# A prelude laid out anew: order and shape of loads, staging of four weight chunks, split signals, orders of three engines

## The chip, the core and the metric

One core of a Trainium2 chip runs the whole program as one launch. Its engines are TensorE (PE in the rows; PEld is its weight load), VectorE (DVE), ScalarE (ACT), GpSimd (POOL) and SyncE (SP), which here only issues DMAs. They run their own instruction streams and meet through semaphores. The metric is the device time of one execution in microseconds (us), lower is better.

## What is computed

Attention with pooled keys and values, then two feed-forward layers, all in float32:

```python
k_p = k.reshape(B, H, Sp, 8, D).mean(axis=3)      # q, k, v: 8 batches, 8 heads, 576 positions, 64
v_p = v.reshape(B, H, Sp, 8, D).mean(axis=3)      # 72 pooled keys and values a head
scores = scale * np.matmul(q, k_p.transpose(0, 1, 3, 2))
attn = np.exp(scores - np.max(scores, axis=-1, keepdims=True))
attn = attn / (np.sum(attn, axis=-1, keepdims=True) + 1e-09)
x = np.matmul(attn, v_p)                           # to 4608 tokens x 512
h = x @ w_in1;  y = (h - np.tanh(h)) @ w_out1      # 512 -> 2048 -> 512
h = y @ w_in2;  out = (h * np.cos(h)) @ w_out2
```

## The kernel before

**Tokens, chunks, products.** The 4608 tokens are 9 tiles of 512 for each layer. A weight matrix is cut into 16 chunks of 128 hidden columns; a chunk c has a piece of w_in (128 x 4 x 128) and a piece of w_out (128 x 512). Each float32 product is three matmuls, since every operand is kept as a rounded part `hi` and a rest `lo`: hi by hi, hi by lo, lo by hi. `hidden(t, c)` (L559) makes chunk c of the hidden values of tile t, 12 matmuls into `h_ps`; `output(t, c)` (L575) adds the chunk's part to `y_ps`, 12 matmuls more. Between them ACT and DVE work out the nonlinear function (`chunk1`, L707 to L715 on ACT and L866 to L876 on DVE), ACT rounds it to `g_hi` (L699) and DVE makes `g_lo` (L856). A body runs, for each c, hidden of chunk c + 2, output of chunk c, and a share of the attention of the next batch.

**Attention.** A batch has five units of 128 queries. For each unit: `scores` on TensorE (L601, 32 small matmuls), `find_max` on DVE (L903, L907), `exps` on ACT (L745, eight instructions and eight reads of sums), `normalise` on DVE (L914 to L924), `turn` on TensorE (L610, five transposes), `copy_turned` on ACT (L752), `values` on TensorE (L627, 32 small matmuls). In tile 0, units 0 to 3 of batch 0 use four sets of buffers, and their results go straight to `x_hi` (ACT, L768) and `x_lo` (DVE, L929); unit 4 reuses set 0.

**Pooled keys and values.** For batch 0, DVE sums k into `kx` (L961) and half of v into `v_main` (L966); POOL sums the other half of v, and the last eight pooled values of each head (`rest_raw`, `v_rest`). For later batches POOL does it all in `prepare` (L460 to L464): two halves of k into `k_sum`, two halves of v into `v_sum`, the rest, then `spread_out` copies them to `kx` (L483), `v_main` (L487) and `v_rest` (L474), once the previous batch no longer needs those. The halves of k and of v share one buffer, `kv_raw`, so that SP issues the load of a half when POOL has summed the one before.

**Weights.** SP loads the first chunks of layer 1 (`load_w`, L283 for w_in, L285 for w_out) into `temps` and `y_stage`; ACT rounds them (`w_hi`, L686 and L687) and DVE makes the rests (`w_lo`, L843 and L845), which counts one semaphore, `w_split`, for both pieces. `hidden` waits for it. Chunks 0 to 4 are split before the body of tile 0 begins (AHEAD = 5), chunk c + 5 within its step c.

The order within each engine and on SP's queue is written out by hand; nothing else sets it. The prelude is the part ahead of the first body.

Of the kernel before, what the change touches and what calls it, by code (L numbers as in the profile page):

```python
# [26 lines left out]
F32 = mybir.dt.float32  # L27
# [20 lines left out]
def pooled_attention_two_ffn_kernel(nc, q_t, k_t, v, w_in1, w_out1, w_in2, w_out2, out, x_t, y_t):  # L48
# [27 lines left out]
    with ctx:  # L76
# [7 lines left out]
        w_in_hi, w_in_lo = (sb(f"w_in_{s}", [P, CH, KB, P], F32R) for s in ("hi", "lo"))  # L84
# [52 lines left out]
        w1_loaded = [sem(f"w1_loaded{i}") for i in range(3)]  # L137
        w1b_loaded = [sem(f"w1b_loaded{i}") for i in range(2)]
        w2_loaded = [sem(f"w2_loaded{i}") for i in range(2)]
        w_hi_done = sem("w_hi_done")  # L140
        w_split = sem("w_split")
# [45 lines left out]
        first_loaded = [sem(f"first_loaded{i}") for i in range(3)]  # L187
# [39 lines left out]
        WARM_UP = 26  # L227
        POOL_STEPS = 15
# [60 lines left out]
        def _(sp):  # L289
# [18 lines left out]
            def load_kv(b, part):  # L308
# [21 lines left out]
            def key_rows(b, a):  # L330
                return v[b].rearrange("(a i) (k q) d -> a k i (q d)", a=2, q=POOL)[a]
# [88 lines left out]
            load_q(0, 1)  # L420
            first_part(2)
            load_q(0, 2)
# [34 lines left out]
        def _(pool):  # L457
# [22 lines left out]
            def spread_out(b):  # L480
# [4 lines left out]
                pool.wait_ge(kx_ready, b)  # L485
                pool.wait_ge(pv_done, UNITS * b)
# [5 lines left out]
            def first_spread():  # L492

                pool.wait_ge(first_loaded[2], 32)
# [3 lines left out]
                pool.wait_ge(rest_loaded, 16 * HEADS)  # L498
# [3 lines left out]
            def prepare(b):  # L502

                for half in range(2):
# [3 lines left out]
                    tree(b, 3 * half, lambda i, j: kr[:, :, i:j], ks.rearrange("p (k o) -> p k o", o=1))  # L508
                for half in range(2):
# [4 lines left out]
                pool.wait_ge(rest_loaded, 16 * HEADS * (b + 1))  # L514
                rest_tree(b, 12)
                spread_out(b)
# [29 lines left out]
        def _(pe):  # L546
            def hidden(t, c, layer):
# [4 lines left out]
                pe.wait_ge(w_split, CH * layer + c + 1)  # L552
# [95 lines left out]

            pe.wait_ge(consts, 1)
            for _ in range(WARM_UP):  # L650
                pe.transpose(h_ps[:, 0, 0:P], ident[:, :], ident[:, :])
            for u in range(4):
                scores(0, u, u)
# [26 lines left out]
        def _(act):  # L680
            def w_hi(layer, c):
# [4 lines left out]
                act.copy(w_in_hi[:, c, :, :].rearrange("p k f -> p (k f)"), stage[:, 0:KB * P])  # L686
                act.copy(w_out_hi[:, c, :], stage[:, KB * P:KB * P + D]).then_inc(w_hi_done, 1)  # L687
# [151 lines left out]
        def _(dve):  # L839
            def w_lo(layer, c):  # L840
                stage = stage_of(layer, c)[0]
                dve.wait_ge(w_hi_done, CH * layer + c + 1)
                dve.tensor_tensor(w_in_lo[:, c, :, :].rearrange("p k f -> p (k f)"), stage[:, 0:KB * P],  # L843
                                  f(w_in_hi[:, c, :, :].rearrange("p k f -> p (k f)")), ALU.subtract)
                dve.tensor_tensor(w_out_lo[:, c, :], stage[:, KB * P:KB * P + D],  # L845
                                  f(w_out_hi[:, c, :]), ALU.subtract).then_inc(w_split, 1)
# [117 lines left out]
            find_max(0, 0)  # L964
            dve.wait_ge(first_loaded[2], 32)
            dve.tensor_reduce(v_main[:, 0:HALF, :], v_first[:, 0:HALF, :].rearrange("p i (q d) -> p i d q", q=POOL),  # L966
                              AX.X, ALU.add).then_inc(first_summed, 1)
            find_max(1, 1)
            dve.wait_ge(zeroed, 8)
            normalise(0, 0)  # L970
            find_max(2, 2)
            normalise(1, 1)
            find_max(3, 3)
            normalise(2, 2)
            first_x_lo(0)
            normalise(3, 3)
            first_x_lo(1)
            w_lo(0, 0)
            first_x_lo(2)
            w_lo(0, 1)  # L980
            first_x_lo(3)
            w_lo(0, 2)
            w_lo(0, 3)
            find_max(4, 0)
            w_lo(0, 4)
            normalise(4, 0)
            chunk1(0, 0)
            chunk1(0, 1)
            body(0, 0, 0, attend=True, first=True)
# [37 lines left out]
```

## Time and profile before

| | us |
|---|---|
| median of 3 runs | 1717.44 |
| lowest and highest | 1716.8, 1717.7 |
| profiled execution, its own time | 1718.59 |
| span of its instructions | 1716.8 |
| what lies around the span | 1.8 |

The profile is of one execution. TensorE is busy for 1691.8 us of the span, DVE for 1161.3, ACT for 886.5 and POOL for 118.6. The mean granted clock of TensorE is 0.991 of full speed.

### The profile page before, as it was taken

What the parts mean: (1) busy time and instruction counts of PE and PEld (TensorE: products, weight loads), DVE (VectorE), ACT (ScalarE), POOL (GpSimd) and SP (SyncE); (2) the same over time, 40 slices, a digit from 0 to 9 for tenths busy, and PEclk for the clock granted to TensorE, in tenths of its full rate; (3) what the DMA queues carried; (4) which work ended last, traced back from release to release, by engine and by line L of the source; (5) the groups of instructions that cost most, each with busy time, mean ns of one, the idle gap of its engine ahead of it and who ended that gap; (6) DMA issues with size and microseconds to landing.
All of it is one profiled execution on the core that took longest, in us unless ns stands there. A gap on an engine that the chain in (4) does not pass through costs nothing.

```text
span 1716.8 us, 27407 instructions
## 1 busy us (share of the span) xinstructions
PE 1691.8 (99%) x9698; PEld 1380.9 (80%) x9698; DVE 1161.3 (68%) x1981; ACT 886.5 (52%) x2079; POOL 118.6 (7%) x151
## 2 busy tenths in 40 slices
PE   6899999999999999999999999999999999999999
PEld 5678787888878788888888888888888888888887
DVE  6787666666666666665688676766666767676665
ACT  6676666666666666664666343434343434333333
POOL 3301202021120200000000000000000000000000
PEclk8899999999999999999999999999999999999999
DMA  7523113131221312020233010000000010101000
GB/s 200 163 83 105 53 47 109 50 92 34 90 66 46 108 43 61 20 83 1 73 99 106 17 40 10 34 16 25 24 17 32 6 42 0 49 0 49 0 25 25
DMA packets 91803, 92.03 MB, mean 54 GB/s; under 512 B 9824, under 2 KB 61024, under 8 KB 91744
## 3 DMA queue, kind: packets, MB, share of 16 engines
q1 hardware_dynamic: 85696, 86.53, 16.5%
q10 hardware_dynamic: 6048, 4.72, 0.9%
q8 instruction: 36, 0.59, 0.1%
q14 instruction: 23, 0.19, 0.0%
HBM read 63.96 MB, written 27.26 MB: 53 GB/s over the span
## 4 chain that ended last, share of the span: by engine, by line
PE 97%; DVE 1%; DMA 1%; ACT 1%; issue 0%; SPq 0%
PE h_ps L559 46%; PE y_ps L575 46%; PE unit_ps L627 2%; PE unit_ps L601 1%; PE unit_ps L610 1%; DMA v_first<-v 1%; DMA y_stage<-w_out 0%; ACT fourth L745 0%; ACT arena L745 0%; DVE v_main L966 0%; DVE g_lo L856 0%; DVE arena L921 0%; DVE temps L869 0%; ACT arena L752 0%; DVE fourth L924 0%
## 5 line engine op out<-in xcount | busy, mean ns | idle before, releaser
L559 PE MATMUL h_ps<-x_hi,w_in_hi 128*128 128x512 f32 x1152 | 458.2, 398 | 1.4 <-DVE x_lo L929 1.4
L559 PE MATMUL h_ps<-x_lo,w_in_hi 128*128 128x512 f32 x1152 | 450.4, 391 | 0.0
L559 PE MATMUL h_ps<-x_hi,w_in_lo 128*128 128x512 f32 x1152 | 450.2, 391 | 0.0
L559 PEld LDWEIGHTS h_ps<-x_hi,w_in_hi 128*128 128x128 f32 x1152 | 217.0, 188 | 50.4 <-issue 5.0
L559 PEld LDWEIGHTS h_ps<-x_hi,w_in_lo 128*128 128x128 f32 x1152 | 216.9, 188 | 46.5
L559 PEld LDWEIGHTS h_ps<-x_lo,w_in_hi 128*128 128x128 f32 x1152 | 217.1, 188 | 43.0
L729 ACT ACTIVATE temps<-temps 128x512 f32<-128x512 f32 x144 | 91.2, 633 | 286.1 <-DVE temps L894 286.1
L866 DVE TENSOR_TENSOR temps<-temps,h_ps 128x512 f32<-128x512 f32 x144 | 99.1, 688 | 201.4 <-ACT temps L715 201.1
L575 PE MATMUL y_ps<-g_hi,w_out_hi 128*128 128x512 f32 x576 | 230.4, 400 | 0.3 <-DVE g_lo L856 0.3
L575 PE MATMUL y_ps<-g_lo,w_out_hi 128*128 128x512 f32 x576 | 226.4, 393 | 0.0
L575 PE MATMUL y_ps<-g_hi,w_out_lo 128*128 128x512 f32 x576 | 225.3, 391 | 0.0
L575 PE MATMUL y_ps<-w_out_hi,g_hi 128*128 128x512 f32 x576 | 224.5, 390 | 0.4 <-DVE g_lo L856 0.4
L575 PE MATMUL y_ps<-w_out_hi,g_lo 128*128 128x512 f32 x576 | 224.4, 390 | 0.0
L575 PE MATMUL y_ps<-w_out_lo,g_hi 128*128 128x512 f32 x576 | 224.4, 390 | 0.0
L856 DVE TENSOR_TENSOR g_lo<-temps,g_hi 128x512 fp32r<-128x512 f32 x288 | 206.7, 718 | 21.8 <-ACT g_hi L699 17.0
L707 ACT ACTIVATE temps<-h_ps 128x512 f32<-128x512 f32 x144 | 86.1, 598 | 236.1 <-PE h_ps L559 231.5
L884 DVE TENSOR_SCALAR temps<-temps 128x512 f32<-128x512 f32 x144 | 61.5, 427 | 198.1 <-ACT temps L725 198.0
L699 ACT CAST g_hi<-temps 128x512 fp32r<-128x512 f32 x288 | 177.7, 617 | 19.4 <-DVE temps L898 10.0
L725 ACT ACTIVATE temps<-h_ps 128x512 f32<-128x512 f32 x144 | 86.0, 597 | 193.1 <-PE h_ps L559 193.1
L575 PEld LDWEIGHTS y_ps<-g_hi,w_out_hi 128*128 128x128 f32 x576 | 108.7, 189 | 26.5 <-DVE g_lo L856 1.5
L575 PEld LDWEIGHTS y_ps<-g_hi,w_out_lo 128*128 128x128 f32 x576 | 108.7, 189 | 23.5
L575 PEld LDWEIGHTS y_ps<-w_out_hi,g_hi 128*128 128x128 f32 x576 | 108.1, 188 | 23.4 <-DVE g_lo L856 0.8
(130 smaller groups left out, 2135.5 us busy)
## 6 DMA issues: line engine op xcount, KB each, us to landing
arena<-q_t SPq DMA_DIRECT2D x38, 256.0 KB, 3.3
y_t<-y_stage SPq DMA_DIRECT2D x36, 256.0 KB, 2.3
x_raw<-y_t SPq DMA_DIRECT2D x36, 256.0 KB, 3.8
out<-y_stage SPq DMA_DIRECT2D x36, 256.0 KB, 2.1
arena<-k_t SPq DMA_DIRECT2D x15, 576.0 KB, 3.9
x_raw<-x_t SPq DMA_DIRECT2D x32, 256.0 KB, 3.7
arena<-v SPq DMA_DIRECT2D x28, 256.0 KB, 3.9
x_t<-arena SPq DMA_DIRECT2D x28, 256.0 KB, 2.4
```

Source lines behind the costliest of these rows:

```text
L559: last = pe.matmul(h_ps[:, c % 2, :], w[:, c, k, :], x[:, k, :], start=(k == 0 and i == 0), stop=(k == KB - 1 and i == 2))
L575: last = pe.matmul(y_ps[:, j, :], a, b, start=(c == 0 and i == 0), stop=(c == CH - 1 and i == 2), skip_group_check=True)
L601: last = pe.matmul(att_ps[s][th * MAIN:(th + 1) * MAIN, at:at + SP], q_place(b, u)[rows, lo:lo + MAIN], kx[rows, j, :], start=True, stop=True)
L610: last = pe.transpose(att_ps[s][:, i * P:(i + 1) * P], parted[s][:, i * P:(i + 1) * P], ident[:, :])
L627: last = pe.matmul(att_ps[s][i % 2 * DH:(i % 2 + 1) * DH, at:at + n], w[rows, i, :], probs_t[s][rows, i if block is None else block, P - n:P],
L699: act.copy(g_hi[:, s, :], tb[:, s, :]).then_inc(g_hi_done, 1)
L707: act.activation(tb[:, s, :], h_ps[:, s, :], ACT.Square).then_inc(square_done, 1)
L725: act.activation(ta[:, s, :], h_ps[:, s, :], ACT.Identity, bias=0.25, scale=0.5 / PI).then_inc(turns_ready, 1)
L729: act.activation(td, tc, ACT.Sin, bias=PI / 2).then_inc(cos_ready, 1)
L856: dve.tensor_tensor(g_lo[:, s, :], tb[:, s, :], f(g_hi[:, s, :]), ALU.subtract).then_inc(g_split, 1)
L866: dve.tensor_tensor(tb[:, s, :], tb[:, s, :], h, ALU.mult).then_inc(cube_done, 1)
L884: dve.tensor_scalar(turns, turns, ROUND, ROUND, ALU.add, ALU.subtract).then_inc(rounded, 1)
```

## The change

It touches what is issued before tile 0 and in tile 0, and the form of two loads in all batches. It leaves the arithmetic as it is.

- **Loads.** q of unit 2 is issued before `v_first`. Main values go into all 128 partitions by one transfer for each of the four heads of a side (before: two transfers of 64 partitions); in later batches two such transfers a half. The rest goes by two transfers of 32 partitions in place of eight of 8. DVE's half of `v_first` has its own semaphore, POOL's another.
- **Weights.** Chunks 0 to 3 are loaded into `early`, memory of the upper half of `w_in_lo`, without waiting for a buffer. Chunks 4 and up go through `y_stage` as before. AHEAD is 4.
- **Signals.** w_in and w_out are split apart, with a semaphore each; `output` waits for its own in tile 0.
- **Orders.** On ACT, DVE and TensorE the steps of the four first units are ordered anew; w_out's casts of chunks 0 to 2 and all of chunk 3 move behind `chunk1(0, 0)` and `chunk1(0, 1)` or beside them. TensorE gets 16 transposes whose result is not used (`BETWEEN`), between scores of units 2 and 3.
- **POOL.** For batch 1 the copy into `kx` comes right after the two sums of k; `spread_out` is cut in two.

```diff
+        w_in_at = nc.sbuf_base
+        w_in_lo = sb("w_in_lo", [P, CH, KB, P], F32R)
+        early = nc.alloc_sbuf_tensor_at("early", [P, CH // 4, 2 * D], F32, offset=w_in_at + CH // 2 * D * 4)
...
+        BETWEEN = 16
...
-        EARLY = 3
-        AHEAD = 5
-
-        WSTAGE1 = [temps[:, 2 * i:2 * i + 2, :].rearrange("p a b -> p (a b)") for i in (0, 2, 1)]
+        EARLY = CH // 4
+        AHEAD = 4
+
+        WSTAGE1 = [early[:, i, :] for i in range(EARLY)]
...
             elif c >= EARLY + 2:
-                eng.wait_ge(w_split, c - 1)
+                eng.wait_ge(w_out_split, c - 1)
             elif c >= EARLY:
-                eng.wait_ge(x_split, 2)
-            elif c == 2:
-                eng.wait_ge(scores_done, 3)
-            elif c == 0:
-                eng.wait_ge(first_summed, 2)
+                eng.wait_ge(pv_done, 2)
...
                 if part < 4:
-                    lo = HALF * (part - 2)
-                    for a in range(2):
-                        sp.dma_start(kv_raw[a * MAIN:(a + 1) * MAIN, 0:HALF * ROW].rearrange("p (i w) -> p i w", i=HALF),
-                                     key_rows(b, a)[0:MAIN, lo:lo + HALF, :]).then_inc(kv_loaded, 16)
+                    for i in range(HALF):
+                        sp.dma_start(kv_raw[:, i * ROW:(i + 1) * ROW],
+                                     main_rows(b, HALF * (part - 2) + i)).then_inc(kv_loaded, 16)
                     return
...
+            def by_side(b):
+                return v[b].rearrange("(a i) (k q) d -> a i k (q d)", a=2, q=POOL)
+
+            def main_rows(b, i):
+
+                return by_side(b)[:, i, 0:MAIN, :]
...
                 for a in range(2):
-                    for i in range(SIDE):
-                        sp.dma_start(rest_raw[a * MAIN + i * REST:a * MAIN + (i + 1) * REST, :],
-                                     key_rows(b, a)[MAIN:SP, i, :]).then_inc(rest_loaded, 16)
+                    sp.dma_start(rest_raw[a * MAIN:a * MAIN + SIDE * REST, :],
+                                 by_side(b)[a, :, MAIN:SP, :]).then_inc(rest_loaded, 16)
...
-                for a in range(2):
-                    sp.dma_start(v_first[a * MAIN:(a + 1) * MAIN, :, :], key_rows(0, a)[0:MAIN, :, :]
-                                 ).then_inc(first_loaded[2], 16)
+                for i in range(SIDE):
+                    sp.dma_start(v_first[:, i, :], main_rows(0, i)).then_inc(first_loaded[2 + i // HALF], 16)
...
+                if isinstance(b, int) and b == 1:
+                    spread_keys(b)
                 for half in range(2):
...
-                pe.wait_ge(w_split, CH * layer + c + 1)
+                pe.wait_ge(w_in_split if layer == 0 else w_out_split, CH * layer + c + 1)
...
+                if isinstance(t, int) and t == 0:
+                    pe.wait_ge(w_out_split, c + 1)
                 pe.wait_ge(g_split, n + 1)
...
+            keep_busy(h_ps[:, 0, 0:P], WARM_UP)
+            scores(0, 0, 0)
+            scores(0, 1, 1)
+            scores(0, 2, 2)
+            keep_busy(h_ps[:, 0, 0:P], BETWEEN)
+            scores(0, 3, 3)
             turn(0, 0)
+            turn(1, 1)
             values(0, 0, 0)
-            turn(1, 1)
             turn(2, 2)
             values(0, 1, 1)
+            turn(3, 3)
             values(0, 2, 2)
-            turn(3, 3)
             values(0, 3, 3)
...
             exps(0, 0)
             exps(1, 1)
+            exps(2, 2)
             copy_turned(0, 0)
-            exps(2, 2)
+            exps(3, 3)
+            copy_turned(1, 1)
             first_x_hi(0)
-            copy_turned(1, 1)
-            exps(3, 3)
             copy_turned(2, 2)
+            copy_turned(3, 3)
             first_x_hi(1)
-            w_hi(0, 0)
+            w_in_hi_part(0, 0)
             first_x_hi(2)
-            copy_turned(3, 3)
-            w_hi(0, 1)
             first_x_hi(3)
-            w_hi(0, 2)
             act.sem_inc(y_free, KB)
-            w_hi(0, 3)
-            w_hi(0, 4)
+            w_in_hi_part(0, 1)
+            w_out_hi_part(0, 0)
+            w_in_hi_part(0, 2)
             exps(4, 0)
-            act.wait_ge(w_split, EARLY)
             chunk1(0, 0)
+            w_out_hi_part(0, 1)
             copy_turned(4, 0)
             chunk1(0, 1)
             stage_x(0, 4, 0)
+            w_out_hi_part(0, 2)
+            w_hi(0, 3)
```

DVE's order follows ACT's: `find_max` of unit 1 ahead of the sum of `v_first`, the rests of w_out behind `chunk1`.

On SP's queue, in the program's first loads, the order before is this; `early` is not there yet, and each row is one transfer with the shape of its destination.

```order
L347 DMA v_first<-v 64x4x512 x2
L304 DMA temps<-q_t 128x4x128
L336 DMA rest_raw<-v 8x512 x8
L304 DMA fourth_q<-q_t 128x4x128
L283 DMA temps<-w_in 128x4x128
L285 DMA temps<-w_out 128x512
L283 DMA temps<-w_in 128x4x128
L285 DMA temps<-w_out 128x512
L318 DMA arena<-k_t 128x2x576
L283 DMA temps<-w_in 128x4x128
L285 DMA temps<-w_out 128x512
L304 DMA arena<-q_t 128x4x128
```

In the change the same stretch reads:

```order
L306 DMA temps<-q_t 128x4x128
L352 DMA v_first<-v 128x1x512 x4
L341 DMA rest_raw<-v 32x1x512 x2
L306 DMA fourth_q<-q_t 128x4x128
L285 DMA early<-w_in 128x4x128
L287 DMA early<-w_out 128x512
L285 DMA early<-w_in 128x4x128
L287 DMA early<-w_out 128x512
L320 DMA arena<-k_t 128x2x576
L285 DMA early<-w_in 128x4x128
L287 DMA early<-w_out 128x512
L306 DMA arena<-q_t 128x4x128
```

q of unit 2 (`temps<-q_t`) moved ahead of `v_first`; eight rows of `rest_raw` became two; k of batch 1 (`arena<-k_t`) stands between the weight chunks as before.

On DVE, the first maxima (L903) and the sum of half of `v_first` (L966) stood before as follows; `unit_ps` and `y_ps` are the scores of units 0, 1 and 2.

```order
L903 TENSOR_REDUCE small<-unit_ps 128x8
L907 TENSOR_SCALAR small<-small 128x8
L966 TENSOR_REDUCE v_main<-v_first 128x128
L903 TENSOR_REDUCE small<-y_ps 128x8
L907 TENSOR_SCALAR small<-small 128x8
L914 TENSOR_SCALAR small<-small 128x8
L917 RECIPROCAL small<-small 128x8
```

In the change (L940 is the maximum, L1004 the sum):

```order
L940 TENSOR_REDUCE small<-unit_ps 128x8
L944 TENSOR_SCALAR small<-small 128x8
L940 TENSOR_REDUCE small<-y_ps 128x8
L944 TENSOR_SCALAR small<-small 128x8
L1004 TENSOR_REDUCE v_main<-v_first 128x128
L940 TENSOR_REDUCE small<-y_ps 128x8
L944 TENSOR_SCALAR small<-small 128x8
```

The second unit's maximum moved ahead of the sum of values.

On ACT, from the results of unit 3 (`x_hi<-h_ps`) to the exps of unit 4, before:

```order
L768 CAST x_hi<-h_ps 128x4x128
L686 CAST w_in_hi<-temps 128x512
L687 CAST w_out_hi<-temps 128x512
L686 CAST w_in_hi<-y_stage 128x512
L687 CAST w_out_hi<-y_stage 128x512
L686 CAST w_in_hi<-y_stage 128x512
L687 CAST w_out_hi<-y_stage 128x512
L745 ACTIVATE arena,small<-unit_ps,small 128x72 x8
L707 ACTIVATE temps<-h_ps 128x512
```

In the change:

```order
L705 CAST w_in_hi<-early 128x512
L710 CAST w_out_hi<-early 128x512
L705 CAST w_in_hi<-early 128x512
L772 ACTIVATE arena,small<-unit_ps,small 128x72 x8
L734 ACTIVATE temps<-h_ps 128x512
L735 ACTIVATE temps<-h_ps 128x512
L741 ACTIVATE temps<-temps 128x512
```

Six casts ahead of these exps became three, none of them from `y_stage`.

## Rows read from the trace of the kernel before

**Rows 1.** Page, its first line.
```profile
span 1716.8 us, 27407 instructions
```

**Rows 2.** Windows: us, busy by engine (instructions), clock, DMA share, GB/s.
```profile
50.00:60.00 10.00, 6.23 (x46) 4.76 (x45) 5.69 (x10) 5.67 (x23) 4.69 (x8) 0.67 0.44 124
70.00:80.00 10.00, 10.00 (x99) 7.68 (x99) 7.46 (x13) 7.28 (x17) 3.70 (x5) 1.00 0.56 159
200.00:1700.00 1500.00, 1500.00 (x8186) 1227.96 (x8185) 1010.18 (x1729) 748.51 (x1689) 68.28 (x78) 1.00 0.14 44
```

**Rows 3.** Chain of waits up to 80 us: start us, us, what.
```profile
3.96 9.56 DMA v_first<-v
...
18.07 1.34 PE unit_ps L610 x5
...
20.27 1.98 PE unit_ps L627 x32
...
45.90 5.00 PE h_ps L559 x12
...
50.89 3.77 issue
...
55.90 5.07 PE y_ps L575 x12
...
60.97 2.76 PE h_ps L559 x12
```

**Rows 4.** Timeline, attention of batch 0: start us, us, engine, line, what, idle before.
```profile
14.70 1.24 PE L601 MATMUL y_ps<-kx,temps 64*64 64x72 f32 x32 [5.21 <-DMA temps<-q_t]
...
16.29 1.24 PE L601 MATMUL h_ps<-kx,fourth_q 64*64 64x72 f32 x32 [0.35 <-DMA fourth_q<-q_t]
...
16.36 0.32 ACT L745 ACTIVATE y_stage<-y_ps,small 128x72 f32<-128x72 f32 x1 [4.07 <-DVE small L907]
...
34.09 0.47 PE L559 MATMUL h_ps<-x_hi,w_in_hi 128*128 128x512 f32 x1 [1.36 <-DVE x_lo L929]
```

**Rows 5.** DMA totals of the stretch 9 to 13.5 us, then 17 to 21.
```profile
DMA packets 951, 1.00 MB, mean 223 GB/s; under 512 B 67, under 2 KB 592, under 8 KB 951
...
DMA packets 1299, 1.42 MB, mean 356 GB/s; under 512 B 65, under 2 KB 835, under 8 KB 1298
```

**Rows 6.** Timeline, DVE and ACT from 36 to 51 us.
```profile
36.35 0.75 DVE L903 TENSOR_REDUCE small<-unit_ps 128x8 f32<-128x576 f32 x1
...
37.55 0.62 ACT L686 CAST w_in_hi<-y_stage 128x512 fp32r<-128x512 f32 x1 [2.60 <-DMA y_stage<-w_out]
...
38.60 0.31 ACT L745 ACTIVATE arena<-unit_ps,small 128x72 f32<-128x72 f32 x1
...
49.96 1.10 DVE L856 TENSOR_TENSOR g_lo<-temps,g_hi 128x512 fp32r<-128x512 f32 x1
```

**Rows 7.** Timeline, POOL's sums for batch 1.
```profile
20.96 1.41 POOL L460 TENSOR_TENSOR arena<-arena 128x576 f32<-128x576 f32 x1 [1.95 <-DMA arena<-k_t]
...
29.92 0.77 POOL L464 TENSOR_TENSOR arena<-arena 128x144 f32<-128x144 f32 x1
...
39.46 1.67 POOL L460 TENSOR_TENSOR arena<-arena 128x512 f32<-128x512 f32 x1 [8.77 <-DMA arena<-v]
...
42.02 0.78 POOL L464 TENSOR_TENSOR arena<-arena 128x128 f32<-128x128 f32 x1
...
53.90 0.67 POOL L483 TENSOR_TENSOR kx<-arena,ones 128x288 f32<-128x288 f32 x1
```

**Rows 8.** Timeline, SP's DMA issues.
```profile
13.82 0.43 SPq L318 DMA_DIRECT2D arena<-k_t  x1
...
44.12 0.59 SPq L304 DMA_DIRECT2D arena<-q_t  x1
```

**Rows 9.** DMA issues to 75 us: count, KB each, median us to landing.
```profile
arena<-q_t SPq DMA_DIRECT2D x6, 256.0 KB, 4.9
arena<-v SPq DMA_DIRECT2D x6, 256.0 KB, 4.3
```

More of the change, by code:

```diff
@@ L134, in pooled_attention_two_ffn_kernel @@
         att_ps = [ps[:, 0:2, :].rearrange("p a b -> p (a b)") for ps in (unit_ps, y_ps, y_ps[:, 2:4, :], h_ps)]
-        w1_loaded = [sem(f"w1_loaded{i}") for i in range(3)]
+        w1_loaded = [sem(f"w1_loaded{i}") for i in range(4)]
         w1b_loaded = [sem(f"w1b_loaded{i}") for i in range(2)]
         w2_loaded = [sem(f"w2_loaded{i}") for i in range(2)]
-        w_hi_done = sem("w_hi_done")
-        w_split = sem("w_split")
+        w_in_hi_done = sem("w_in_hi_done")
+        w_out_hi_done = sem("w_out_hi_done")
+        w_in_split = sem("w_in_split")
+        w_out_split = sem("w_out_split")
         x_loaded = [sem(f"x_loaded{i}") for i in range(KB)]
@@ L186, in pooled_attention_two_ffn_kernel @@
         x_stored = [sem(f"x_stored{i}") for i in range(2)]
-        first_loaded = [sem(f"first_loaded{i}") for i in range(3)]
+        first_loaded = [sem(f"first_loaded{i}") for i in range(4)]
         first_summed = sem("first_summed")
@@ L420, in _ @@
             load_q(0, 1)
+            load_q(0, 2)
             first_part(2)
-            load_q(0, 2)
             sp.wait_ge(zeroed, 4)
@@ L513, in prepare @@
                          v_sum[:, half * HALF:(half + 1) * HALF, :].rearrange("p i (o d) -> p i o d", o=1))
-                pool.wait_ge(rest_loaded, 16 * HEADS * (b + 1))
+                pool.wait_ge(rest_loaded, 32 * (b + 1))
                 rest_tree(b, 12)
-                spread_out(b)
+                if not (isinstance(b, int) and b == 1):
+                    spread_keys(b)
+                spread_values(b)
             pool.memset(ident[:, :], 0.0).then_inc(zeroed, 1)
@@ L647, in _, with keep_busy @@
             pe.sem_inc(chunk_done, 1)
+            def keep_busy(dst, times):
+                for _ in range(times):
+                    pe.transpose(dst, ident[:, :], ident[:, :])
             pe.wait_ge(consts, 1)
[L650 to L653, printed above, removed]
+            keep_busy(h_ps[:, 0, 0:P], WARM_UP)
[4 more added lines that the diff above has]
+            scores(0, 3, 3)
             turn(0, 0)
+            turn(1, 1)
             values(0, 0, 0)
-            turn(1, 1)
             turn(2, 2)
             values(0, 1, 1)
+            turn(3, 3)
             values(0, 2, 2)
-            turn(3, 3)
             values(0, 3, 3)
@@ L685, in w_hi, with w_out_hi_part @@
                     act.wait_ge(chunk_done, CH * (TILES - 1) + c + 2)
-                act.copy(w_in_hi[:, c, :, :].rearrange("p k f -> p (k f)"), stage[:, 0:KB * P])
-                act.copy(w_out_hi[:, c, :], stage[:, KB * P:KB * P + D]).then_inc(w_hi_done, 1)
+                act.copy(w_in_hi[:, c, :, :].rearrange("p k f -> p (k f)"), stage[:, 0:KB * P]
+                         ).then_inc(w_in_hi_done, 1)
+            def w_out_hi_part(layer, c):
+                stage = stage_of(layer, c)[0]
+                act.copy(w_out_hi[:, c, :], stage[:, KB * P:KB * P + D]).then_inc(w_out_hi_done, 1)
+            def w_hi(layer, c):
+                w_in_hi_part(layer, c)
+                w_out_hi_part(layer, c)
             def x_hi_part(t):
@@ L839, in _, with w_in_lo_part, w_out_lo_part @@
         def _(dve):
-            def w_lo(layer, c):
[L841 to L846, printed above, removed]
+            def w_in_lo_part(layer, c):
+                stage = stage_of(layer, c)[0]
+                dve.wait_ge(w_in_hi_done, CH * layer + c + 1)
+                dve.tensor_tensor(w_in_lo[:, c, :, :].rearrange("p k f -> p (k f)"), stage[:, 0:KB * P],
+                                  f(w_in_hi[:, c, :, :].rearrange("p k f -> p (k f)")), ALU.subtract
+                                  ).then_inc(w_in_split, 1)
+            def w_out_lo_part(layer, c):
+                stage = stage_of(layer, c)[0]
+                dve.wait_ge(w_out_hi_done, CH * layer + c + 1)
+                dve.tensor_tensor(w_out_lo[:, c, :], stage[:, KB * P:KB * P + D],
+                                  f(w_out_hi[:, c, :]), ALU.subtract).then_inc(w_out_split, 1)
+            def w_lo(layer, c):
+                w_in_lo_part(layer, c)
+                w_out_lo_part(layer, c)
             def x_lo_part(t, blocks):
@@ L964, in _ @@
             find_max(0, 0)
+            find_max(1, 1)
             dve.wait_ge(first_loaded[2], 32)
@@ L967, in _ @@
                               AX.X, ALU.add).then_inc(first_summed, 1)
-            find_max(1, 1)
+            find_max(2, 2)
             dve.wait_ge(zeroed, 8)
             normalise(0, 0)
-            find_max(2, 2)
+            find_max(3, 3)
             normalise(1, 1)
-            find_max(3, 3)
             normalise(2, 2)
+            normalise(3, 3)
             first_x_lo(0)
-            normalise(3, 3)
             first_x_lo(1)
-            w_lo(0, 0)
+            w_in_lo_part(0, 0)
             first_x_lo(2)
-            w_lo(0, 1)
             first_x_lo(3)
-            w_lo(0, 2)
-            w_lo(0, 3)
             find_max(4, 0)
-            w_lo(0, 4)
+            w_in_lo_part(0, 1)
+            w_out_lo_part(0, 0)
+            w_in_lo_part(0, 2)
             normalise(4, 0)
             chunk1(0, 0)
+            w_out_lo_part(0, 1)
             chunk1(0, 1)
+            w_out_lo_part(0, 2)
+            w_lo(0, 3)
             body(0, 0, 0, attend=True, first=True)
```

20 lines of the change are left out of this document (9 added, 11 removed).

## The prediction

> **What bounds the kernel now.** The page gives the span, 1716.8 us [rows 1]; the windows say which stretches have room. From 70 us on TensorE is busy for the whole of each window, 10.00 of 10.00 and later 1500.00 of 1500.00, at a granted clock of 1.00, with DMA at 0.14 [rows 2]. Nothing that the change does to loads, ACT or DVE can shorten that part: its length is the number of matmuls. The window 50:60 is another matter: TensorE 6.23 of 10.00, clock 0.67 [rows 2]. So I measure the change by one mark: the start of hidden(0,3), the hidden products of chunk 3 of the first token tile, at 60.97 us in the chain of waits [rows 3]. From there the chain is TensorE's own work at full clock (2.76 for 12 matmuls). The gain is 60.97 minus the time at which the changed kernel gets there, unless a wait comes back later.
>
> The chain ahead of the mark, to be read top down [rows 3]: v_first's load until 13.52 (3.96 + 9.56); a turn of five transposes in 1.34 and values in 1.98; hidden(0,2) from 45.90, 5.00 where the same 12 matmuls take 2.76 after the mark; 3.77 of "issue" before the scores of unit 0 of batch 1; output(0,0) from 55.90 in 5.07. Slow matmuls and waits go together: 5.00 and 5.07 against 2.76 are the lower and the upper of the clock's two levels (1.2 and 2.4 GHz), and TensorE falls to the lower one after it has stood still.
>
> **Stage 1, up to hidden(0,0), at 34.09 now** [rows 4]. ACT has four units of exps to make. It starts those of unit 1 at 16.36 after 4.07 idle, waiting for DVE's find_max [rows 4]. That find_max stands on DVE behind the sum of v_first, which the load releases at 13.52 [rows 3]. The change puts find_max(1) ahead of that sum, so these 4.07 go. The next things to be late are the queries. Unit 2's scores waited 5.21 for them until 14.70, unit 3's began at 16.29 [rows 4]. q for unit 2 now stands ahead of v_first's 1 MB, which at the 223 GB/s of its stretch [rows 5] is 4.7 us: about 10 us. q for unit 3 keeps the same bytes ahead of it, but no longer eight separate issues; v in 128 partitions should move nearer the 356 GB/s that 128-partition transfers got in 17:21 [rows 5], some 1.8 us less: about 14.5. Both come early enough for exps that follow each other 4 us sooner.
>
> The trace shows the 64-partition load at 223 GB/s and the 128-partition ones at 356 [rows 5]. The Trainium skill (SBUF — State Buffer, Door 1) says that DMA bandwidth goes by how many of 16 ports the partitions reach, and that partitions 0 to 63 reach half; the trace agrees in direction, and by it the gain of this load could reach 2.3 us where I count 1.8. That does not change the sum, which has these loads hidden behind the exps.
>
> Sixteen transposes are added between the scores of units 2 and 3. At five in 1.34 [rows 3] they cost 4.3 us at most. I cost them at nothing, as TensorE waits there for q of unit 3; with that cover gone they would delay unit 3 by up to 4.3. They may keep the clock up: a values step takes 1.98 now [rows 3], and 1.1 if it shrinks as hidden does from 5.00 to 2.76, so four of them could give 3.5 more. I take 4.1 and no clock gain, since the step whose row is nearest, values of unit 0, ran at the lower level; ends 0 (the chain moves onto q of unit 3) and 7.6. Hidden(0,0) then starts at 34.1 - 4.1 = 30.0.
>
> **Stage 2, hidden(0,0) to hidden(0,2): 11.8 now** (45.90 - 34.09). Here ACT casts chunks 2, 3 and 4 before exps of unit 4; chunk 4 makes it wait 2.60 until 37.55, then two casts until 38.60 [rows 6]. From exps at 38.60 to hidden(0,2) at 45.90 it is 7.3: exps, normalise, the turn, ACT's and DVE's part of chunk 0. In the change only w_in of chunks 1 and 2 and w_out of chunk 0 stand ahead of those exps, three casts of half a microsecond, all from data loaded long before; hidden needs only w_in's split. The exps then wait for their own find_max (0.75 for its first instruction [rows 6], after scores that end as hidden begins): 0.9 after hidden(0,0) instead of 4.5. Stage 2 becomes 0.9 + 7.3 = 8.2, 3.6 less. Ends: 0 if the weight loads are late after all, and 4.5.
>
> **Stage 3, hidden(0,2) to the mark: 15.1 now** (60.97 - 45.90). The 3.77 wait is for kx of batch 1: POOL writes it at 53.90, after all fifteen steps of its sums, although those of k were complete at 30.69 (29.92 + 0.77) [rows 7]. The change writes kx right after these. That wait goes, and three others show. g_lo of chunk 0 ended at 51.06 (49.96 + 1.10) [rows 6], 5.2 after hidden(0,2) began; without it output(0,0) can't start. x of unit 4 must be staged, which ACT does before that. And q for unit 0 of batch 1 was issued only at 44.12 [rows 8], since SP holds it behind the second half of v of batch 1, which waits until POOL has summed the first half (39.46, after 8.77 of waiting [rows 7]). That place on SP is unchanged. I work it forward: k of batch 1 is issued before the third weight chunk at about 10 instead of 13.82 [rows 8] and landed at 20.96 [rows 7], so about 18.5; POOL's two k sums then end near 28.3 (30.69 less 2.4); v's first half lands 4.3 later (the median of the issues [rows 9]), 32.6 to 33; its sum takes 3.3 (39.46 to 42.80, where 42.02 + 0.78 is its last step [rows 7]), so v's second half and q go out at 36.3 to 37.6, and q lands 4.9 later [rows 9], 42.5. Hidden(0,2) begins at 30.0 + 8.2 = 38.2, so g_lo allows 43.4. The two fall together: scores of 0.7, output(0,0) from about 43.3 at full clock, since TensorE has stood still for little more than 2 us, about 2.9. The mark comes at 46.2, and stage 3 is 8.0, 7.1 less. Ends: 3.0 less (q later by 2 and the lower clock, 2.2 + 2.1 more), and 9 less.
>
> Costed at nothing: the extra wait for w_out's split in the first tile, which those casts reach some 8 us ahead; more semaphores; one chunk fewer prepared ahead, as loads still go out one chunk-step before their cast. After the mark DVE has 7.46 of 10.00 to do in 70:80 [rows 2], so it has room to keep up, though little.
>
> **The sum.** 4.1 + 3.6 + 7.1 = 14.8. The profiled execution took 1718.59 with its span of 1716.8, 1.2 above the median of 1717.44; it would come to 1703.8, and the median to 1702.6.
>
> **Rivals.**
> The stall moves (0.15). kx is early, but q of batch 1 and v's sums hold TensorE, its clock falls, and hidden(0,2) and output(0,0) stay at 5.0 and 5.1. For it: SP's order there is not mended. Against: k starts 4 us sooner. Stage 3 then gives 3 or less: 4.1 + 3.6 + 2 = 9.7, so 1707.7; with stage 1 short as well 1712.
>
> The loads were the limit (0.05). The same bytes come over the same 16 engines; if q of unit 3 lands no earlier than 16.29, weights and q of batch 1 no earlier than now, stages 1 and 2 give nothing, and stage 3 the difference between waiting for kx until 54.66 and for that q until some 2 earlier: 1715.4. Against: from 17 on DMA moved 356 GB/s, so it had rate to spare while v went at 223 [rows 5].
>
> The v loads turn slow (0.21): the other side. The new transfers are 128 partitions of one row, but on the memory side their outermost step is the two halves of the heads, of length 2. If a transfer is spread by its outermost step, each runs on two engines of 16. At 356 GB/s over 16 [rows 5], 22 per engine, 256 KB take 5.9 instead of about 1, or 4.8 if the mean of that stretch is a fifth below what an engine can do, which I allow. Four of them last 19 to 24 from about 9.3, everything queued behind shares those two engines, and q of unit 3 arrives at 29 to 34. Hidden(0,0) follows some 11 later, at 40 to 45. For batch 1 two halves of v add 8 to 10 each ahead of q, whose scores come at 68 to 79 in place of 54.7. The kernel is then 12 to 24 slower: 1729 to 1741, say 1734. It decides from the point at which a v transfer lasts over about 3 us, for then q of batch 1 misses today's 54.7 less the 8 us in hand. No load of the trace has an outermost step under eight, so no row bears on it either way; q, k and weights, with 128, ran at full rate.
>
> The rule behind this rival is the Trainium skill's (DMA: Bandwidth & Descriptors, "Why a DMA increments its semaphore by 16 and not by 1"): the number of engines is the largest up to 16 that divides both sides' slowest dimension, here 2. No run here shows it.
>
> **Numbers.** My forecast 0.59, the stall 0.15, the limit of loads 0.05, slow v 0.21. I forecast 1702.6, with a range of 1697 to 1716: the low end adds the clock gain of stage 1 and two more of stage 3 to the sum, the high end reaches over the stall and the load limit, and slow v is left out (0.21). A measurement here tells 0.2%, 3.4 us, from no change: faster 0.74 (forecast and stall), same 0.05, slower 0.21.
>
> **What would show it.** Right: exps of unit 1 right behind those of unit 0; q of unit 2 landing near 10; exps of unit 4 within 1.5 us of hidden(0,0); kx before 32; hidden(0,3) at 43 to 50; TensorE full from there. Wrong: v_first landing after 16; scores of batch 1 waiting for q beyond 48; DVE late for g_lo after the mark.

## The result: slower, 1742.8 us

The changed kernel takes 1742.8 us (median of 4, 1742.25 to 1743.85) beside 1717.6 for the kernel before: ratio 1.0147, interval [1.0131, 1.0163]. I had forecast 1702.6 and a faster kernel. What happened is the rival named "the v loads turn slow".

The page of the changed kernel begins with its span; before it was 1716.8 [rows 1]:

```profile
span 1742.1 us, 27352 instructions
```

The span has grown by 25.3 us (1742.1 - 1716.8). Windows (us, busy by engine with instructions, clock, DMA share, GB/s) show where they are:

```profile
20.00:30.00 10.00, 0.00 (x0) 0.00 (x0) 3.01 (x7) 2.52 (x16) 0.00 (x0) 0.50 0.40 122
...
60.00:70.00 10.00, 0.00 (x0) 0.00 (x0) 0.47 (x1) 1.30 (x3) 2.43 (x3) 0.52 0.15 43
70.00:80.00 10.00, 1.59 (x33) 1.48 (x34) 0.30 (x1) 0.00 (x0) 2.19 (x3) 0.50 0.30 90
...
200.00:1700.00 1500.00, 1499.70 (x8266) 1225.33 (x8265) 1006.14 (x1729) 754.58 (x1712) 69.60 (x85) 1.00 0.14 45
```

The first number after the width is TensorE's busy time. It does nothing at all in 20:30 and in 60:70, and 1.59 in 70:80, a window that was full before [rows 2]. From 200 on TensorE is as full as before. These are two separate holes, one in the prelude and one ahead of batch 1, and in the second the DMA engines are nearly idle too (0.15 of them busy). So TensorE waits for a transfer, and the transfer is not held up by a shortage of DMA.

The DMA totals of 9 to 13.5 us, then of 17 to 21, the stretches of [rows 5], show how few engines work. The q1 row is packets, MB, share of 16 engines.

```profile
DMA packets 113, 0.25 MB, mean 55 GB/s; under 512 B 0, under 2 KB 0, under 8 KB 112
...
q1 hardware_dynamic: 112, 0.23, 13.1%
...
DMA packets 100, 0.20 MB, mean 50 GB/s; under 512 B 2, under 2 KB 2, under 8 KB 100
```

Where 223 and 356 GB/s were moved there are now 55 and 50, and 13.1% of 16 engines is 2.1 engines' worth of work: about 26 GB/s each. The four transfers of `v_first` run on two engines: packet by packet, the trace has two under way for most of the stretch from 9 us, now and then three or four, never fewer than two.

The chain of waits (start us, us, what) shows who waits behind that:

```profile
4.53 2.39 SPq L352
...
6.96 3.38 SPq L352
...
10.38 3.56 SPq L352
...
13.98 7.13 SPq L341
...
48.47 12.68 DMA arena<-v
...
64.46 13.06 DMA arena<-v
```

Two things are to be seen. SP itself stands still: issuing a `v_first` transfer (L352) takes up to 3.56, and the first of the two for the rest (L341) 7.13, so q of unit 3 and all weights go out late. And for batch 1 each half of v takes 12.68 and 13.06 from the end of its issue to landing, where the median from issue to landing was 4.3 [rows 9].

The timeline, with rows that answer to [rows 3, 4] and [rows 6 to 8] (start us, us, engine, line, what, idle before):

```profile
3.75 10.19 SPq L352 DMA_DIRECT2D v_first<-v  x4
...
9.28 0.73 PE L613 MATMUL y_ps<-kx,temps 64*64 64x72 f32 x32
...
12.21 0.36 ACT L772 ACTIVATE y_stage<-y_ps,small 128x72 f32<-128x72 f32 x1
...
13.98 7.82 SPq L341 DMA_DIRECT2D rest_raw<-v  x2
...
21.85 0.45 SPq L306 DMA_DIRECT2D fourth_q<-q_t  x1
...
30.69 1.26 POOL L463 TENSOR_TENSOR v_first<-v_first 128x512 f32<-128x512 f32 x1 [27.29 <-DMA v_first<-v]
...
32.77 1.24 PE L613 MATMUL h_ps<-kx,fourth_q 64*64 64x72 f32 x32 [20.86 <-DMA fourth_q<-q_t]
...
46.15 0.47 PE L569 MATMUL h_ps<-x_hi,w_in_hi 128*128 128x512 f32 x1 [1.40 <-DVE x_lo L966]
...
47.90 1.00 POOL L486 TENSOR_TENSOR kx<-arena,ones 128x288 f32<-128x288 f32 x1
...
54.21 0.50 PE L569 MATMUL h_ps<-x_hi,w_in_hi 128*128 128x512 f32 x1 [0.22 <-DVE temps L913]
...
57.36 0.69 DVE L893 TENSOR_TENSOR g_lo<-temps,g_hi 128x512 fp32r<-128x512 f32 x1
...
65.02 3.16 SPq L306 DMA_DIRECT2D arena<-q_t  x1
...
78.41 1.24 PE L613 MATMUL unit_ps<-kx,arena 64*64 64x72 f32 x32 [21.19 <-DMA arena<-q_t]
79.57 0.79 PE L587 MATMUL y_ps<-g_hi,w_out_hi 128*128 128x512 f32 x1
...
84.64 0.39 PE L569 MATMUL h_ps<-x_hi,w_in_hi 128*128 128x512 f32 x1
```

The orders did what they were to do: unit 2's scores at 9.28, the exps of unit 1 at 12.21 instead of 16.36, kx long before it is needed. But unit 3's scores stand 20.86 for a q that SP issued at 21.85, so hidden(0,0) comes at 46.15 instead of 34.09. `g_lo` is ready at 58.05 (57.36 + 0.69); the scores of batch 1 still wait until 78.41 for their q, issued at 65.02 behind both halves of v. After that stand the clock is at its lower level (0.50 in 70:80), and output(0,0) takes 5.07 (79.57 to 84.64). hidden(0,3), the mark, starts at 84.64. In the timeline of before that row is this (the chain puts it at 60.97):

```profile
60.80 0.40 PE L559 MATMUL h_ps<-x_hi,w_in_hi 128*128 128x512 f32 x1
```

So 23.8 of the 25.3 us are lost by then.

### The profile page after: what moved, and what is told of

The parts are those of the page before. It is cut to its first block, busy times and chain, and to the rows that moved or that the text cites. A ratio compares the mean times of both kernels' runs of the same rounds, so it can differ in the third digit from the quotient of the medians.

```text
span 1742.1 us, 27352 instructions
## 1 busy us (share of the span) xinstructions
PE 1687.5 (97%) x9714; PEld 1377.5 (79%) x9714; DVE 1152.7 (66%) x1981; ACT 885.4 (51%) x2079; POOL 113.4 (7%) x151
## 3 DMA queue, kind: packets, MB, share of 16 engines
q1 hardware_dynamic: 84160, 86.00, 15.5%
## 4 chain that ended last, share of the span: by engine, by line
PE 91%; DMA 4%; SPq 2%; POOL 1%; issue 1%; ACT 1%; DVE 1%; ACTq 0%; POOLq 0%
PE y_ps L587 44%; PE h_ps L569 43%; PE unit_ps L639 2%; DMA arena<-v 1%; PE unit_ps L613 1%; DMA x_t<-arena 1%; PE unit_ps L622 1%; DMA arena<-k_t 1%; SPq L352 1%; DMA y_stage<-w_out 1%; POOL arena L463 1%; SPq L341 0%; POOL arena L467 0%; POOL arena L465 0%; SPq L287 0%
## 5 line engine op out<-in xcount | busy, mean ns | idle before, releaser
L903 DVE TENSOR_TENSOR temps<-temps,h_ps 128x512 f32<-128x512 f32 x144 | 98.9, 687 | 207.9 <-ACT temps L742 207.8
```

The source lines that it names most:

```text
L903: dve.tensor_tensor(tb[:, s, :], tb[:, s, :], h, ALU.mult).then_inc(cube_done, 1)
```

## The experiments

Marks are starts in the timeline, as above; the chain of A puts its mark at 53.20, the figure that the expectations use. Each time is a median, its ratio taken to runs of the kernel before beside it (medians of 1716.4 to 1717.6; the first row has that of A to D).

| kernel | us | ratio, interval | hidden(0,0) | scores(1,0) | mark |
|---|---|---|---|---|---|
| before | 1717.2 | | 34.09 | 54.66 | 60.80 |
| after | 1742.8 | 1.0147 [1.0131, 1.0163] | 46.15 | 78.41 | 84.64 |
| A: after, all v by 64 | 1709.9 | 0.9964 [0.9951, 0.9976] | 30.37 | 47.40 | 53.03 |
| B: A, rest by 8 | 1708.9 | 0.9961 [0.9946, 0.9975] | 29.75 | 46.08 | 51.91 |
| C: before, v by 128 | 1751.6 | 1.0209 [1.0192, 1.0226] | 51.19 | 85.93 | 91.59 |
| D: before, rest by 32 | 1714.9 | 0.9987 [0.9978, 0.9997] | 34.22 | 53.26 | 59.20 |
| E: after, only v_first by 64 | 1726.6 | 1.0062 [1.0047, 1.0078] | 30.39 | 62.61 | 67.53 |
| F: after, only later v by 64 | 1725.2 | 1.0054 [1.0039, 1.0069] | 47.77 | 61.01 | 65.07 |
| G: before, v_first 62 + 2 | 1738.1 | 1.0128 [1.0112, 1.0143] | 53.43 | 74.56 | 80.03 |
| H: before, v_first 60 + 4 | 1718.0 | 1.0011 [1.0002, 1.0021] | 35.14 | 55.38 | 61.03 |
| I: A, q ahead of v | 1708.1 | 0.9949 [0.9935, 0.9962] | 30.30 | 41.29 | 45.27 |
| J: I without BETWEEN | 1707.2 | 0.9951 [0.9937, 0.9965] | 30.54 | 41.55 | 45.53 |
| K: A, kx late | 1714.4 | 0.9984 [0.9975, 0.9993] | 31.92 | 51.22 | 57.54 |
| L: before, kx early, q ahead | 1712.4 | 0.9976 [0.9966, 0.9986] | 35.78 | 49.19 | 54.52 |

**A and B: the change without its new form of the v loads.** A puts transfers of 64 partitions back in both places; `v_first` takes four of them, not two as in the kernel before, so that each half keeps its own semaphore. B also puts the eight transfers of the rest back, with the counts that wait for them.

```diff
-                for i in range(SIDE):
-                    sp.dma_start(v_first[:, i, :], main_rows(0, i)).then_inc(first_loaded[2 + i // HALF], 16)
+                for h in range(2):
+                    for a in range(2):
+                        sp.dma_start(v_first[a * MAIN:(a + 1) * MAIN, h * HALF:(h + 1) * HALF, :],
+                                     key_rows(0, a)[0:MAIN, h * HALF:(h + 1) * HALF, :]).then_inc(first_loaded[2 + h], 16)
...
-                    for i in range(HALF):
-                        sp.dma_start(kv_raw[:, i * ROW:(i + 1) * ROW],
-                                     main_rows(b, HALF * (part - 2) + i)).then_inc(kv_loaded, 16)
+                    lo = HALF * (part - 2)
+                    for a in range(2):
+                        sp.dma_start(kv_raw[a * MAIN:(a + 1) * MAIN, 0:HALF * ROW].rearrange("p (i w) -> p i w", i=HALF),
+                                     key_rows(b, a)[0:MAIN, lo:lo + HALF, :]).then_inc(kv_loaded, 16)
```

In B also:

```diff
-                    sp.dma_start(rest_raw[a * MAIN:a * MAIN + SIDE * REST, :],
-                                 by_side(b)[a, :, MAIN:SP, :]).then_inc(rest_loaded, 16)
+                    for i in range(SIDE):
+                        sp.dma_start(rest_raw[a * MAIN + i * REST:a * MAIN + (i + 1) * REST, :],
+                                     key_rows(b, a)[MAIN:SP, i, :]).then_inc(rest_loaded, 16)
```

> The change with one thing undone: the main values of v are loaded by transfers of 64 partitions again (two a half, in v_first and in the later batches); all else stays. Theory 1, two engines: v's new transfers are slow because their memory side begins with a step of length 2. Then v lands at over 200 GB/s here, q of unit 3 before 16 us, hidden(0,3) starts at 43 to 50 us in place of 84.64, and the time is 1700 to 1707. Theory 2, the rest: its new transfers of 32 partitions with an outermost step of 4 hold the queue. Then q of unit 3 still lands after 20 us and the time stays above 1720. Theory 3, the new order itself costs: v fast, and still above 1717.

> As a_v64, and the rest by eight transfers of 8 partitions again, as in the kernel before. Theory 1: within 2 us of a_v64, either way: six more issues of some 0.3 us on SP against 64 KB over 4 engines. Theory 2: only this one is fast, more than 10 us faster than a_v64.

The slowness is gone: 1709.9, and 1708.9 with the rest by eights, a difference inside the intervals. Still, A lies above the range of its theory (1700 to 1707, mark at 43 to 50). The timeline of A:

```profile
3.75 2.69 SPq L357 DMA_DIRECT2D v_first<-v  x4
...
13.81 0.56 SPq L320 DMA_DIRECT2D arena<-k_t  x1
...
16.59 0.73 PE L619 MATMUL h_ps<-kx,fourth_q 64*64 64x72 f32 x32 [3.84 <-DMA fourth_q<-q_t]
...
31.34 0.32 ACT L778 ACTIVATE arena<-unit_ps,small 128x72 f32<-128x72 f32 x1 [0.58 <-DVE small L950]
...
32.30 0.99 POOL L492 TENSOR_TENSOR kx<-arena,ones 128x288 f32<-128x288 f32 x1
...
37.36 1.58 POOL L469 TENSOR_TENSOR arena<-arena 128x512 f32<-128x512 f32 x1 [4.07 <-DMA arena<-v]
...
38.64 0.50 PE L575 MATMUL h_ps<-x_hi,w_in_hi 128*128 128x512 f32 x1 [0.45 <-DVE temps L919]
...
41.94 0.59 SPq L306 DMA_DIRECT2D arena<-q_t  x1
...
47.40 1.24 PE L619 MATMUL unit_ps<-kx,arena 64*64 64x72 f32 x32 [5.74 <-DMA arena<-q_t]
48.56 0.80 PE L593 MATMUL y_ps<-g_hi,w_out_hi 128*128 128x512 f32 x1
```

Four issues of `v_first` now take 2.69 of SP, not 10.19, for the same megabyte. But A is 7 us above the forecast: q of batch 1 goes out at 41.94, its scores wait 5.74, and output(0,0) runs at the lower level again (48.56 to 53.03, 4.5).

**C and D: the same two forms put into the kernel before**, each alone. C puts the change's four transfers into `v_first` and two a half later, of 128 partitions, into the kernel before; D puts in its two transfers for the rest. The counts that wait for the transfers go with them.

> The kernel before with one thing added: the main values of v by the change's transfers of 128 partitions; order, staging and signals are those of before. Theory 1: each v transfer takes some 5 us, v_first lands near 24 to 28 us, q of units 2 and 3 behind it later still, and batch 1's two halves 10 us each; the time is 1735 to 1750. Theory 2 or 3: 1715 to 1719, as the rest and the order are old.

> The kernel before with the rest of v by two transfers of 32 partitions (outermost step 4 in memory) in place of eight of 8. Theory 1: 1715 to 1719: 64 KB on 4 engines is 0.7 to 1 us of them, and six issues fewer on SP. Theory 2: over 1725.

The form of the v loads alone makes the kernel before 2.1% slower (1751.6, just above the expected 1750); the rest by 32 partitions costs nothing. The new orders are thus not what slows the changed kernel; it is 9 us better than C.

**E and F: how much each of the two places costs.** E takes only the upper part of A's diff (`v_first`), F only the lower (`kv_raw`).

> The changed kernel with only v_first (v of batch 0) loaded by 64 partitions; v of batch 1 and later stays at 128. Theory 'both places cost': hidden(0,0) is back at 30 to 31; v of batch 1 still lands some 12 to 13 us after its issue instead of some 4, so the q behind it on SP goes out some 8 us later than in a_v64 (41.94), at 49 to 52, and the mark is at 60 to 67, against 53.20 in a_v64; time 1716 to 1724. Rival 'only v_first matters, v of batch 1 is covered': mark within 2 us of 53.2, time 1708 to 1711.5.

> The mirror image: v_first by 128 partitions as in the changed kernel, v of batch 1 and later by 64. Theory 'both places cost': hidden(0,0) stays near 46 as in the changed kernel (46.15), the mark comes some 23 us behind it as in a_v64 (53.20 - 30.37 = 22.8) or sooner, since the loads of batch 1 wait less behind other work: 63 to 69; time 1719 to 1726. Rival 'only v_first matters': time as the changed kernel, 1740 to 1744.

Against A, slow v of batch 1 and later costs 16.7 (E) and slow `v_first` 15.3 (F), 32.0 in sum; with both it is 32.9 (1742.8 - 1709.9). So the two add up. The scores of batch 1 in E and then in F:

```profile
62.61 1.24 PE L618 MATMUL unit_ps<-kx,arena 64*64 64x72 f32 x32 [21.14 <-DMA arena<-q_t]
...
61.01 0.73 PE L617 MATMUL unit_ps<-kx,arena 64*64 64x72 f32 x32 [0.73 <-DMA arena<-q_t]
```

In E, hidden(0,0) is back at 30.39, and the scores of batch 1 wait 21.14 for q, which went out at 49.28 and was needed at about 41; in F, hidden(0,0) stays late (47.77) and that wait is 0.73. E came out 2.6 above its expected range: I had let that q land 5 after its issue, but behind the second half of v it took 13 (scores at 62.61).

**G and H: is it the outermost step?** Both split the two `v_first` transfers of the kernel before, of 64 partitions each, into a large and a tiny one.

```diff
-                    sp.dma_start(v_first[a * MAIN:(a + 1) * MAIN, :, :], key_rows(0, a)[0:MAIN, :, :]
-                                 ).then_inc(first_loaded[2], 16)
+                    for lo, n in ((0, MAIN - 2), (MAIN - 2, 2)):
+                        sp.dma_start(v_first[a * MAIN + lo:a * MAIN + lo + n, :, :], key_rows(0, a)[lo:lo + n, :, :]
+                                     ).then_inc(first_loaded[2], 16)
```

G is 62 + 2 as shown, H has 4 in the place of 2 (60 + 4).

> The kernel before, with v of batch 0 loaded by transfers of 62 and 2 partitions to each side instead of one of 64; the two little ones move 3% of the bytes. Theory 'the number of pieces decides': a transfer is dealt to as many engines as the largest divisor of its outermost length, up to 16; 62 = 2 x 31 gives two engines. v_first then lands 10 to 16 us later than in before, hidden(0,0) comes at 42 to 52, time 1725 to 1736. Rival 'only a length under 16 is slow': v_first lands within 2 us of before, time within 3 us of 1717.

> As b_v62 but split 60 + 4: the same four transfers, 60 has the divisor 15, 62 only 2. Theory 'the number of pieces decides': v_first moves on 15 engines again, with the 6% of the bytes in the little ones on 4; it lands within 3 us of before and the time is 1716 to 1721, though b_v62 was 1738.1. Rival 'the splitting itself, or the two extra transfers, made b_v62 slow': 1732 to 1740.

SP's issues of `v_first` and the DMA totals of 9 to 13.5 us in G:

```profile
3.20 18.73 SPq L348 DMA_DIRECT2D v_first<-v  x4
...
DMA packets 85, 0.17 MB, mean 39 GB/s; under 512 B 0, under 2 KB 0, under 8 KB 85
...
q1 hardware_dynamic: 85, 0.17, 13.0%
```

and in H:

```profile
3.20 1.79 SPq L348 DMA_DIRECT2D v_first<-v  x4
...
DMA packets 824, 0.91 MB, mean 203 GB/s; under 512 B 52, under 2 KB 488, under 8 KB 824
...
q1 hardware_dynamic: 824, 0.91, 108.3%
```

In G two engines' worth of work is done again (13.0% of 16 is 2.1), at 39 GB/s; POOL sees its half of `v_first` at 32.96. The two little transfers hold 16 KB each, so most of the 0.17 MB of that stretch is from the large ones. In H the stretch moves 203 GB/s at a share of 108.3%, with other loads among it already, and POOL starts at 14.96 (13.66 before). Both have four transfers of the same megabyte, and SP stands 18.73 over them in G, 1.79 in H. G is later than expected: 1738.1 for 1736 at most, hidden(0,0) at 53.43 for 52. 62 has 2 as its largest divisor up to 16, 60 has 15. A long outermost step is not enough; what it can be divided by decides. That is the rule of the Trainium skill (DMA: Bandwidth & Descriptors, "Why a DMA increments its semaphore by 16 and not by 1") as the prediction gave it. Here runs bear it out at 2, 62 and 60: counted packet by packet over that stretch, the trace of G has two under way for nine tenths of the time and never fewer, that of H never fewer than 15, and that of the kernel before never fewer than 16.

**I and J: the wait that was left in A.** I moves one line on SP; J also sets `BETWEEN = 0`, so that the sixteen unused transposes fall away.

```diff
             load_w(sp, 0, 5)
+            load_q(1, 0)
             load_kv(1, 2)
             load_kv(1, 3)
-            load_q(1, 0)
             load_kv(1, 4)
```

> a_v64 (the changed kernel with its main transfers of v by 64 partitions again; 1709.9 us, the mark, hidden(0,3), at 53.20) with load_q(1, 0) moved ahead of load_kv(1, 2) on SP. In a_v64 the q of batch 1 is issued at 41.94 and lands 5.32 us later, scores(1,0) waits 5.74 us for it until 47.40, and output(0,0) then starts at 4.56 us long. Theory 'q stalls': q is now issued some 5 us earlier and lands before g_lo ends (42.49), scores(1,0) starts at 42.5 to 43.5, output(0,0) takes 2.3 to 3.5 us, the mark is at 45 to 48 and the time 1702 to 1705. Rival 'the next one stalls': v's first half for batch 1, now behind q, makes values(1,0) late, mark 51 to 53.5, time 1708 to 1710.5.

> a_v64_q with BETWEEN = 0: without the sixteen transposes that hold TensorE busy between the scores of batch 0 and its values. Theory 'they hold the clock': scores and values of stage 1 run at the lower level, hidden(0,0) comes 1 to 4 us later than in a_v64_q, time +1 to +4 us. Rival 'TensorE waits there for other engines anyway': hidden(0,0) within 0.5 us, time within 1 us of a_v64_q.

The timeline of I:

```profile
41.29 0.73 PE L619 MATMUL unit_ps<-kx,arena 64*64 64x72 f32 x32
...
41.49 0.83 DVE L899 TENSOR_TENSOR g_lo<-temps,g_hi 128x512 fp32r<-128x512 f32 x1
...
42.43 0.47 PE L593 MATMUL y_ps<-g_hi,w_out_hi 128*128 128x512 f32 x1 [0.40 <-issue]
...
45.27 0.39 PE L575 MATMUL h_ps<-x_hi,w_in_hi 128*128 128x512 f32 x1
...
49.91 0.47 PE L593 MATMUL y_ps<-g_hi,w_out_hi 128*128 128x512 f32 x1 [1.76 <-DVE g_lo L899]
```

and what TensorE waits for in it from 40 us on (total, times, longest):

```profile
PE y_ps L593 <- DVE g_lo L899: 3.0, 4, 1.8
```

The place is right: no wait for q, output(0,0) at full clock (2.84), the mark at 45.27, inside the range of 'q stalls'. The time is not: 1708.1 lies above its 1702 to 1705, in the rival's range. The profiled execution, the fastest of five, took 1705.8 with a span of 1704.1, 4.2 less than A's 1708.3. A mark 7.8 earlier gives back only 4.2: the next to be late is DVE, whose `g_lo` TensorE now awaits for 3.0, after 0.4 in A; DVE is busy 9.90 of 10.00 in 40:50 there. That makes 2.6 of the 3.6; I have not placed the rest. The medians, 1708.1 and 1709.9, are too close for their intervals to part I from A. Against before, I is 0.5% faster; nothing here beat it by more than its interval.

J shows the transposes do nothing for the time: hidden(0,0) 0.24 later, the time the same. The clock in 10:20 does fall without them, from 0.88 to 0.69, but there TensorE waits for others.

**K and L: kx.** K copies kx of batch 1 in its old place, behind all of POOL's sums:

```diff
-                if isinstance(b, int) and b == 1:
-                    spread_keys(b)
                 for half in range(2):
...
-                if not (isinstance(b, int) and b == 1):
-                    spread_keys(b)
+                spread_keys(b)
                 spread_values(b)
```

L puts the early copy (the - lines above, with `spread_out` cut in two) into the kernel before, and `load_q(1, 0)` ahead of `load_kv(1, 2)`.

> a_v64 with kx of batch 1 copied after both of POOL's sums, as in the kernel before. Theory 'kx early pays': kx comes at 52 to 53 instead of 32.30, scores(1,0) starts at 52.5 to 54 instead of 47.40, the mark is at 57 to 60, time 1714 to 1717, so nothing is left of the gain against before. Rival 'kx is covered by q': scores(1,0) starts less than 1.5 us later, time within 2 us of a_v64.

> The kernel before with two of the change's orders alone: kx of batch 1 copied ahead of POOL's sums of v, and the q of batch 1 put on SP ahead of both halves of v (the change itself leaves it behind them). Theory 'kx and q make up stage 3': kx at 31 to 36 instead of 53.90, q lands before 50, the 3.77 us stall ahead of scores(1,0) is gone and output(0,0) is shorter than 5.07; mark 54 to 57.5 instead of 60.97, time 1710 to 1714. Rival 'the next one is late' (DVE's splits, w_in/w_out loads now behind q): mark over 59, time 1715.5 to 1718.

The scores of batch 1 in K:

```profile
51.22 1.24 PE L616 MATMUL unit_ps<-kx,arena 64*64 64x72 f32 x32 [7.70 <-POOL kx L492]
```

They wait 7.70 for kx. K loses 4.6 against A by the medians, 3.4 by the ratios, as the two did not run side by side. In K's profile 1.55 of it is there at hidden(0,0), ahead of the moved copy, which its edit does not explain. L gains 4.0 on the kernel before with two small moves: the stand of 3.77 is gone and the mark is 6.3 earlier, though output(0,0) now waits 1.70 for `g_lo`.

## Why the prediction was wrong

**The step that failed** is the price of the v loads in stage 1: "v in 128 partitions should move nearer the 356 GB/s", 1.8 us less. They moved at 55. The same term failed in stage 3, where v's first half for batch 1 was to land 4.3 after its issue: it took 12.68, and the second half 13.06. I compared the partitions of the destination and left the memory side's outermost step of 2 to a rival at 0.21, since no row of before has so short a step. That rival was right in nearly all of its parts: v_first landed by 30.69 (28 to 33 by its terms) at 26 GB/s an engine (I had 22, up to a fifth more allowed), q of unit 3 at 32.77 (29 to 34), 8.4 and 8.8 more for each half of v (8 to 10), scores of batch 1 at 78.41 (68 to 79). Only hidden(0,0) at 46.15 was later than my 40 to 45, since it follows that q by 13.4 and not by 11, and the time was 1.8 above the rival's range of 1729 to 1741. One step was missing in it: SP stands still over the issues of these transfers, so that unit 3's q is not only slow behind v but goes out at 21.85, in A at 8.01. That the loss comes from this form is shown by A, C, E and F. What the prediction took from the Trainium skill on ports (SBUF — State Buffer, Door 1) stays open: no run loads v into 128 partitions on all engines.

**Stage 1 otherwise** was right in its number, in part by luck: A has hidden(0,0) at 30.37 (30.0), with exps of unit 1 right behind those of unit 0. But q of unit 3 came no earlier in A (scores at 16.59, before 16.29), and the clock, which I had counted at no gain, did give some. The windows of 20 to 30 us, before and then in A:

```profile
20.00:30.00 10.00, 8.87 (x111) 7.36 (x111) 6.56 (x15) 8.91 (x40) 4.76 (x6) 0.51 0.43 129
...
20.00:30.00 10.00, 8.71 (x175) 7.18 (x175) 6.92 (x14) 7.00 (x21) 3.85 (x5) 0.76 0.62 183
```

TensorE has 175 instructions in the window where it had 111, in no more busy time: its clock is 0.76 there, not 0.51. The values of units 1 and 2 take about 1.0 each instead of 1.75, which by the sum is some 1.5 of the 3.7 us gained. The transposes did not cause this: without them J has 0.80 in the same window, where I has 0.78. They cost nothing and gave nothing, as costed.

**Stage 2** was right: 8.06 in the changed kernel (54.21 - 46.15) and 8.27 in A, where I had 8.2, and for the reason given: exps of unit 4 start 0.97 behind hidden(0,0) in A (31.34), where I had 0.9.

**Stage 3** was wrong in A in a second link, beside the v loads: I let k of batch 1 go out at about 10; it went at 13.81, as before, since a weight issue ahead of it on SP stood for 2.83. So every step of the working came late: kx at 32.30, v's first half at 37.36 instead of 32.6 to 33, q out at 41.94 instead of 36.3 to 37.6, and the clock fell for output(0,0). Without the slow v, the kernel would have come nearest to "the stall moves" (1707.7), not to my forecast, though hidden(0,2) did not stay at the lower level as that rival had it. That A's 1709.9 lies inside my range of 1697 to 1716 is no merit of the working of stage 3. (The low end of that stage, 3.0 less, is 2.8 by its own terms, 7.1 - 2.2 - 2.1.) With q moved (I), the mark comes at 45.27, by `g_lo`, as stage 3 had it (46.2); K shows that kx early was worth some 3 to 4.6.

**The mark as a measure** holds where nothing comes back: 23.8 of 25.3 in the changed kernel, 7.8 of 8.5 in A. In I it promises 15.5 and gives 12.7, since DVE is full there (9.90 of 10.00). I had written that DVE late for `g_lo` would be a sign against me; in I it is.

## What to carry to other kernels

Before a load gets a new shape, write down the outermost step of both its sides and the largest divisor up to 16: here 2 halves or 62 rows meant two engines, and 60 or 64 rows did not, whatever the number of partitions. A slow transfer costs twice, by its own landing and by all that stands behind it on its queue, so order a queue by who is waited for first. And when a rule names a price that no row can bear out, try that one form alone first: C would have told it.

## What had not been expected of the hardware

Issuing is no fixed cost: four issues of the same megabyte took 10.19 us of SP on two engines, 2.69 by 64 partitions, and two small transfers behind them 7.82 against 1.48. In G and H four issues of that megabyte took 18.73 and 1.79. And the two engines moved 55 GB/s in the changed kernel but 39 in G. At 13% of the share they looked like an idle DMA, while TensorE stood for 21 us.
